# Turning a mixture slot's rows by a 32x32 block transpose on VectorE instead of TensorE transposes

**Profiler page.** One profiled execution on the slowest core, in us unless ns is written; L12 is line 12 of the kernel. 1 busy time (PEld: TensorE's weight loads), 2 busy tenths in 40 slices (PEclk: granted clock), 3 DMA queues, 4 the chain that ended last, 5 costly groups with the idle time before them and its releaser, 6 DMA issues.

```text
span 1930.1 us, 51730 instructions
## 1 busy us (share of the span) xinstructions
PE 1876.8 (97%) x14089; PEld 1822.6 (94%) x14090; DVE 1252.7 (65%) x4149; ACT 929.3 (48%) x2557; POOL 970.4 (50%) x1471
## 2 busy tenths in 40 slices
PE   8988999999999999799999999999999999999998
PEld 6658999999999999799999999999999999999998
DVE  5776777877877778655655655655655655556555
ACT  5554555555555555444444444444444444444444
POOL 4888665544444444544444444444444444444444
PEclk9989999999999999899999999999999999999999
DMA  8734433323323233322322322322322322322221
GB/s 283 231 106 142 131 119 109 126 87 121 113 83 119 76 118 114 119 64 62 95 63 63 97 63 63 103 63 67 98 63 67 95 63 69 97 63 79 82 63 48
DMA packets 114051, 187.34 MB, mean 97 GB/s; under 512 B 21723, under 2 KB 88275, under 8 KB 111719
## 3 DMA queue, kind: packets, MB, share of 16 engines
q1 hardware_dynamic: 73943, 106.58, 18.8%
q0 software_dynamic: 39936, 79.95, 12.4%
q10 hardware_dynamic: 144, 0.49, 0.1%
HBM read 113.18 MB, written 77.88 MB: 99 GB/s over the span
## 4 chain that ended last, share of the span: by engine, by line
PE 83%; DVE 6%; issue 5%; POOL 3%; DVEq 1%; ACT 1%; DMA 1%; ACTq 0%; POOLq 0%; SPq 0%
PE bank L1215 26%; PE bank L1216 12%; PE bank L1196 7%; PE bank L1199 7%; PE bank L1200 7%; PE bank L1198 7%; PE bank L1197 7%; POOL rows_of_mixture L1310 2%; PE bank L1059 2%; PE bank L1185 2%; DVE h_l L902 1%; PE bank L1135 1%; PE bank L1186 1%; DVE w1ml L698 1%; DVE w1ll L699 1%
## 5 line engine op out<-in xcount | busy, mean ns | idle before, releaser
L1215 PE MATMUL bank<-w2hl,h_h 128*128 128x384 f32 (+1 forms) x2832 | 862.6, 369 | 10.7 <-DVE h_l L902 8.0
L1216 PE MATMUL bank<-w2hl,h_l 128*128 128x192 f32 (+1 forms) x2832 | 721.2, 255 | 0.0
L594 ACT ACTIVATE h_h<-bank 128x512 fp32r<-128x512 f32 x708 | 423.3, 598 | 301.5 <-PE bank L1200 276.8
L902 DVE SCALAR_TENSOR_TENSOR h_l<-bank,h_h 128x512 fp32r<-128x512 f32 x708 | 478.1, 689 | 126.7 <-ACT h_h L594 79.0
L1215 PEld LDWEIGHTS bank<-w2hl,h_h 128*128 128x128 f32 x2832 | 533.5, 188 | 16.6 <-DVE h_l L902 11.8
L1216 PEld LDWEIGHTS bank<-w2hl,h_l 128*128 128x128 f32 x2832 | 542.6, 192 | 0.0
L1196 PE MATMUL bank<-x_h,w1mh 128*128 128x256 f32 x1416 | 404.0, 285 | 7.1 <-DVE x_h L866 7.1
L1199 PE MATMUL bank<-x_h,w1lh 128*128 128x256 f32 x1416 | 402.3, 284 | 0.0
L1198 PE MATMUL bank<-x_h,w1ml 128*128 128x256 f32 x1416 | 400.6, 283 | 0.0
L1200 PE MATMUL bank<-x_h,w1ll 128*128 128x256 f32 x1416 | 399.9, 282 | 0.0
L1197 PE MATMUL bank<-x_l,w1mh 128*128 128x256 f32 x1416 | 399.1, 282 | 0.0
(11 more groups left out here) (207 smaller groups left out, 2024.1 us busy)
## 6 DMA issues: line engine op xcount, KB each, us to landing
rows<-rows_of_mixture SPq DMA_DIRECT2D x179, 208.0 KB
raw<-in_w_of_both SPq DMA_DIRECT2D x18, 1024.0 KB
raw<-in_w_of_both SPq DMA_DIRECT2D x18, 768.0 KB
out<-zeros SPq DMA_DIRECT2D x61, 192.0 KB
x_in<-in_x SPq DMA_DIRECT2D x15, 768.0 KB
raw<-in_moe_w_turned SPq DMA_DIRECT2D x8, 768.0 KB
rows_of_mixture<-pad_rows SPq DMA_DIRECT2D x22, 208.0 KB, 8.9
rows_of_mixture<-x_in,pos POOLq DMA_INDIRECT x248
```

Of the source, the lines that this page charges most:

```text
L594: nc.scalar.activation(h_h[:, 2 * p:2 * p + 2, :].rearrange("p c t -> p (c t)"), bank[1 + p][:], ACT.Relu).then_inc(hh_ready[m], 1)
L902: V.scalar_tensor_tensor(h_l[:, 2 * p:2 * p + 2, :].rearrange("p c t -> p (c t)"), bank[1 + p][:], 0.0, h_h[:, 2 * p:2 * p + 2, :].rearran ...
L1215: T.matmul(dst, h_h[:, c, tok], both, start=(c == 0), stop=False)
L1216: last = T.matmul(bank[5 + a][:, 0:width], h_l[:, c, tok], w2hl[:, c, 0:width], start=False, stop=(c == F // P - 1))
```

**Starting point.**

| what | value |
|---|---|
| median time of three runs | 1928.93 us |
| profiled execution's span | 1930.1 us |
| TensorE busy (matmul) | 1876.8 us, 97% |
| VectorE busy | 1252.7 us, 65% |
| ScalarE busy | 929.3 us, 48% |
| GpSimd busy | 970.4 us, 50% |
| DMA | 187.34 MB in 114051 packets |

**Task.**

```python
x = _attn_ref(...)                      # 14336 x 192
# mixture 1: one expert per token
for e in range(E):
    mask = expert_idx == e
    h = np.maximum(x[mask] @ w1[e], 0.0)        # 192 -> 1024
    out[mask] = gate_w[mask, None] * (h @ w2[e])  # 1024 -> 192
# mixture 2: two experts per token, logits with noise
for e in range(E):
    for k in range(2):
        mask = top2[:, k] == e
        h = np.maximum(x[mask] @ w1[e], 0.0)
        out[mask] += top2_w[mask, k, None] * (h @ w2[e])
```

**Patch.**

`load_rows` loads only the 16 bookkeeping columns, with tokens 2p and 2p+1 on partition p. A new `load_blocks` loads x in blocks of 32 tokens by 32 columns, in four transfers of 32 partitions each: quadrant j of the partitions gets column block j and, below it, block 4 or 5 (the lower 64 columns, twice). VectorE turns all 16 blocks of a slot in one `transpose` after the third of four evictions, and SyncE refills the block buffer as soon as that is done. The split of x reads the turned tile in SBUF: one ScalarE copy, one VectorE subtraction. The lower 64 columns now stand twice in x, and their weights have the high part in partitions 0 to 63 and the low part in 64 to 127 of one tile (`w1s`), so that the five products of layer 1 stay five. ScalarE's `pair_low` and TensorE's `transpose_rows` are gone.

```diff
+Q = 32
+QUADS = P // Q
...
-                    sp_.dma_start(rows[:, :, 0:ROW], rows_dram[m][bass.ds(r, SLOT), :].rearrange("(a p) w -> p a w", p=P)
+                def load_blocks(r):
+                    six = rows_dram[m][bass.ds(r, SLOT), META:ROW].rearrange("(t k) (b w) -> t k b w", t=Q, w=Q)
+                    for j in range(QUADS):
+                        low = QUADS + j % 2
+                        sp_.dma_start(blocks[j * Q:(j + 1) * Q], six[:, :, j:low + 1:low - j, :]).then_inc(blocks_loaded[m], 16)
...
+                    sp_.dma_start(rows[:], rows_dram[m][bass.ds(r, SLOT), 0:META].rearrange("(p a) w -> p a w", a=SUBS)
...
-                            until((xt2_done[m], start + j + 1),
-                                  (captured[m], start + j + 1))
+                            until((x_turned[m], start + j + 1))
+                            load_blocks(row_of(e, (E - 1) * CAP) + j * SLOT + SLOT)
+                            until((captured[m], start + j + 1))
                             load_rows(row_of(e, (E - 1) * CAP) + j * SLOT + SLOT)
...
-                nc.scalar.activation(w1mh[:, f], raw1m[:, f], ACT.Copy)
-                nc.scalar.activation(w1lh[:, f], raw1l[:, f], ACT.Copy).then_inc(w1h_ready, 1)
+                nc.scalar.activation(w1hs[:, :, f], raw1[:, :, f], ACT.Copy).then_inc(w1h_ready, 1)
...
-                V.tensor_tensor(w1ll[:, f], raw1l[:, f], w1lh[:, f], ALU.subtract).then_inc(w1_ready, 1)
+                V.tensor_tensor(w1s[DL:P, f], raw1l[DL:P, f], w1s[DL:P, f], ALU.subtract).then_inc(w1_ready, 1)
...
+                    act.wait_ge(x_turned[m], s + 1)
+                    nc.scalar.activation(x_hl[:, 0], turned[:], ACT.Copy).then_inc(xh_ready[m], 1)
...
+                def turn_x(s):
+                    dve.wait_ge(blocks_loaded[m], 16 * QUADS * s + 16 * QUADS)
+                    V.transpose(turned[:].rearrange("p b (a t k) -> p k a b t", a=SUBS, t=Q),
+                                blocks[:].rearrange("p (k a) b w -> p k a b w", a=SUBS)).then_inc(x_turned[m], 1)
...
-                    V.tensor_tensor(x_l[:], bank[0][:, 0:SLOT], x_h[:, 0:SLOT], ALU.subtract)
-                    for a in range(SUBS):
-                        own, other = slice(a * DL, (a + 1) * DL), slice((1 - a) * DL, (2 - a) * DL)
-                        cols = slice(SLOT + a * P, SLOT + (a + 1) * P)
-                        last = V.tensor_tensor(x_h[other, cols], bank[0][own, SLOT:SLOT + P], x_h[own, cols], ALU.subtract)
-                    last.then_inc(xl_ready[m], 1)
+                    V.tensor_tensor(x_hl[:, 1], turned[:], x_hl[:, 0], ALU.subtract).then_inc(xl_ready[m], 1)
...
                         relu_l(s, p)
+                        if p == PAIRS - 2:
+                            turn_x(s + 1)
...
-                def transpose_rows(s):
-                    pe.wait_ge(rows_ready[m], s + 1)
-                    pe.wait_ge(xl_ready[m], s)
-                    for a in range(SUBS):
-                        T.transpose(bank[0][:, a * P:(a + 1) * P], rows[:, a, META:META + DM], ident[:])
-                    T.transpose(bank[0][:, SLOT:SLOT + P], low_pair[:], ident[:]).then_inc(xt2_done[m], 1)
...
+                        T.matmul(dst, w1mh[:, f], x_hl[:, 0, 0, :], start=True, stop=False)
+                        T.matmul(dst, w1ml[:, f], x_hl[:, 0, 0, :], start=False, stop=False)
+                        T.matmul(dst, w1s[:, f], x_hl[:, 0, 1, :], start=False, stop=False)
+                        if (p, i) == (0, 0):
+                            pe.wait_ge(xl_ready[m], s + 1)
+                        T.matmul(dst, w1mh[:, f], x_hl[:, 1, 0, :], start=False, stop=False)
+                        last = T.matmul(dst, w1s[:, f], x_hl[:, 1, 1, :], start=False, stop=True)
```

More of the change, by code:

```diff
@@ L180, in attention_and_two_mixtures @@
         raw2 = sb("raw2", [P, F // P, D])
-        w1mh, w1ml = sb("w1mh", [P, F], f32r), sb("w1ml", [P, F], f32r)
-        w1lh, w1ll = sb("w1lh", [P, F], f32r), sb("w1ll", [P, F], f32r)
+        w1hs, w1ml = sb("w1hs", [P, 2, F], f32r), sb("w1ml", [P, F], f32r)
+        w1mh, w1s = w1hs[:, 0, :], w1hs[:, 1, :]
         w2hl = sb("w2hl", [P, F // P, 2 * WY], f32r)
[L184 to L187, removed]
+        rows = sb("rows", [P, SUBS, META])
+        blocks = sb("blocks", [P, SLOT // Q, 2, Q])
+        turned = sb("turned", [P, 2, SLOT])
+        x_hl = sb("x_hl", [P, 2, 2, SLOT], f32r)
         h_h, h_l = sb("h_h", [P, F // P, SLOT], f32r), sb("h_l", [P, F // P, SLOT], f32r)
@@ L243, in attention_and_two_mixtures @@
         w1_ready, w2_ready = sem("w1_ready"), sem("w2_ready")
-        rows_loaded, rows_ready, xt2_done, xh_ready, xl_ready = two("rows_loaded"), two("rows_ready"), two("xt2_done"), two("xh_ready"), two("xl_ready")
+        rows_loaded, blocks_loaded, x_turned, xh_ready, xl_ready = two("rows_loaded"), two("blocks_loaded"), two("x_turned"), two("xh_ready"), two("xl_ready")
         l1_done, hh_ready, hl_ready, l2_done = two("l1_done"), two("hh_ready"), two("hl_ready"), two("l2_done")
@@ L366, in _ @@
                     until((scattered2[0], ((sooner + 1) // 2 + missing) * SENT), (scattered2[1], (sooner // 2 + missing) * SENT),
-                          (captured[0], first_total + 1))
+                          (captured[0], first_total + 1), (x_turned[0], first_total + 1))
+                load_blocks(0)
                 load_rows(0)
@@ L412, in _ @@
                             until((padded[m], 16 * e + 16 + 16 * m),
-                                  (xt2_done[m], start + j + 1),
-                                  (captured[m], start + j + 1))
+                                  (x_turned[m], start + j + 1))
+                            load_blocks(row_of(e + 1, E * CAP))
+                            until((captured[m], start + j + 1))
                             load_rows(row_of(e + 1, E * CAP))
@@ L430, in _ @@
                 first_total = total = total_of(sp_, m)
-                until((rows_loaded[m], 16 * total + 16))
+                until((rows_loaded[m], 16 * total + 16), (blocks_loaded[m], 16 * QUADS * total + 16 * QUADS))
         @block.scalar
@@ L561, in _ @@
             for m in range(2):
[L562 to L565, removed]
                 def split_x(s):
-                    act.wait_ge(xt2_done[m], s + 1)
-                    nc.scalar.activation(x_h[:, 0:SLOT], bank[0][:, 0:SLOT], ACT.Copy)
-                    for a in range(SUBS):
-                        own = slice(a * DL, (a + 1) * DL)
-                        last = nc.scalar.activation(x_h[own, SLOT + a * P:SLOT + (a + 1) * P], bank[0][own, SLOT:SLOT + P], ACT.Copy)
-                    last.then_inc(xh_ready[m], 1)
+                    act.wait_ge(x_turned[m], s + 1)
+                    nc.scalar.activation(x_hl[:, 0], turned[:], ACT.Copy).then_inc(xh_ready[m], 1)
                 width = WY if m == 0 else D
@@ L589, in capture @@
                     act.wait_ge(weight_now[0], s)
+                    act.wait_ge(rows_loaded[0], 16 * s + 16)
                     nc.scalar.activation(meta_n[:], rows[:, :, 0:META], ACT.Copy).then_inc(captured[0], 1)
@@ L623, in body @@
                             softplus(s)
-                        if p == 1:
-                            pair_low(s + 1)
                         if p == 2 and m == 0:
@@ L640, in body @@
                         split_w2_h(PART0[m] + e + 1, PAIRS - 1)
-                pair_low(0)
                 split_x(0)
@@ L996, in body @@
                     assert link.n == STEPS, link.n
+                turn_x(0)
                 split_x(0)
@@ L1179, in _ @@
                     T.matmul(bank[6][:, 0:E], ones_b[0:TILE, :], seen[:, :, CHUNK], start=True, stop=True).then_inc(counted[m], 1)
-                def transpose_rows(s):
-                    pe.wait_ge(rows_ready[m], s + 1)
-                    pe.wait_ge(xl_ready[m], s)
-                    for a in range(SUBS):
-                        T.transpose(bank[0][:, a * P:(a + 1) * P], rows[:, a, META:META + DM], ident[:])
-                    T.transpose(bank[0][:, SLOT:SLOT + P], low_pair[:], ident[:]).then_inc(xt2_done[m], 1)
                 def layer1(s, e, p):
                     if p == 0:
-                        pe.wait_ge(xl_ready[m], s + 1)
+                        pe.wait_ge(xh_ready[m], s + 1)
                     pe.wait_ge(w1_ready, PAIRS * (PART0[m] + e) + p + 1)
@@ L1233, in second_half @@
                 def second_half(s, e):
-                    transpose_rows(s + 1)
                     for p in range(PAIRS):
@@ L1238, in second_half @@
                             second_ranks(s)
-                transpose_rows(0)
                 for p in range(PAIRS):
```

**Estimate beforehand.** TensorE was taken to bound the two mixtures. 1929 us less 59 for the transposes plus 15 in charges gave 1885, taken as 1878 because VectorE's extra work should mostly hide; range 1862 to 1935 us.

**Effect.** Faster: a run takes 0.61% less time than it did.

The changed kernel took 1916.72 us (median of four, 1915.53 to 1917.41) against 1928.57 us (the kernel before, now the median of four): a ratio of 0.9939, 95% interval 0.9926 to 0.9952. It is faster by 12 us, where 1929 - 1878 = 51 were forecast. The profiled execution spans 1915.4 us.

The account below looks back on a forecast made before the run.

Parts of the forecast that it names:

- the loss that the prediction feared: Load of x: if short packets cost 78 ns, a slot takes over 11 us, about 2130 us in all; slower given 0.21.
- The gain on TensorE: Between layer 1 and layer 2: removing three transposes saves 0.33 us per slot, 59 us over 179 slots.
- VectorE's share: VectorE per slot: gains a transpose and a subtraction, up to 0.7 us each, loses 1.0 us; up to 0.4 us more.
- charged 5 us for the whole kernel: VectorE's evictions: only the last eviction's low part comes later, by the transpose; charged 5 us.
- should mostly hide: VectorE's extra work in the slots: expected to mostly hide, so 1878 us was taken instead of 1885.
- The transpose was estimated: VectorE, each slot: up to 0.7 us, from the 128x512 low part of an eviction (688 ns).
- The risk that was named: Load of x per slot: 2048 packets of 128 B at 45 ns take 5.8 us, fitting under the 9.7 us slot.
- the bad case: Load of x: at 78 ns per packet the blocks alone take 10 us, the kernel about 2130 us; slower given 0.21.
- The 10 us charged for the load: The two starts and the slots with weight loads: 10 us added to the forecast.

**Why the prediction was wrong.**

The time lay inside the range of 1862 to 1935 us, but the gain was 12 us where 51 were forecast. That it lay inside is luck as far as the reason goes: the loss came from VectorE, while the loss that the prediction feared was the load's.

**The gain on TensorE was right.** The prediction took the three transposes of a slot, 0.33 us in the chain, as wholly on the path that sets the end. Ordinary slots fell from 10.04 to 9.73 us in mixture 1 and from 9.68 to 9.36 us in mixture 2; over 139 such slots that is 44.6 us.

**The step that failed is VectorE's share.** The prediction gave VectorE 0.4 us more per slot, pointed to 291 busy us of 500 in mixture 2, charged 5 us for the whole kernel, and then took 7 us off its sum because this work "should mostly hide". The size per slot was near: from start to start it was 0.5 us. Wrong was that it hides everywhere. The busy share is an average over mostly ordinary slots of one mixture. Where one expert's slots end and the next one's begin, VectorE also splits the new weights: in mixture 1 it then works almost without a pause, and in mixture 2 it does so from the first eviction to the split of x. The main cause of the small result is that the change put more work on VectorE in just these slots: an expert's last slot and the next one's first took 24.01 us together instead of 21.63 in mixture 1, and 21.57 instead of 20.45 in mixture 2. Over the 14 such pairs that is 24.5 us lost, where the forecast had 0.33 us gained in each of their 28 slots, 9 us.

That VectorE's work is what is paid there was shown from both sides. With the transpose cut to a quarter in mixture 2, 1.38 us less per pair, the pair fell by 1.44 us, and by nothing in mixture 1, which kept the whole transpose. With the transpose done twice, some 1.9 us more per pair, the pairs rose by 1.89 us in mixture 1 and by 2.23 us in mixture 2 (1.7 to 1.8 us in four of its seven pairs), and ordinary slots of mixture 2 by nothing. In mixture 1 less work was tried only with a cheaper weight split, 0.6 us less per pair: its pairs fell by 0.56 us.

**Two terms were too small.** The transpose was estimated at up to 0.7 us from another 128x512 operation, and took 1.09 us (0.94 us until the next operation started). And the prediction did not price the new form of the weight split at all: with the low columns' subtraction in place on 64 of 128 partitions, operations follow each other 0.43 to 0.45 us apart instead of 0.34, 0.8 us more in each last slot. With this operation made full-width into a tile of its own, the pairs fell by 0.56 and 0.46 us. The kernel took 1901.5 us then, though half of that further gain came from ordinary slots, through faster matmuls whose reason was not found.

**The place and the clock are not the cause.** The page of the changed kernel invites the reading that the transpose delays the marks for which the rank matmuls wait (17.4 us in mixture 1), and that the falls of TensorE's clock to half after such waits do the rest. With the transpose moved behind the marks, that wait fell to 5.6 us, the wait for the evictions' low parts rose from 12.1 to 24.1 us, and in the last slot around 440 us the two came to 1.49 us both times. That kernel took 1917.2 us, no less than before the move. As to the clock, the five pairs of mixture 1 in which it fell took 24.06 us and the two in which it stayed full 23.90 us, and in mixture 2 the pairs lost time at a granted clock of 1.00.

**The risk that was named did not come.** The blocks' load was priced at 45 ns for each of 2048 short packets, and at 78 ns for the bad case. A packet of that queue took 20 ns on average, and VectorE waited for blocks 9.2 us in the whole kernel. The 10 us charged for the load at the two starts and in the slots with weight loads had the wrong reason in the latter: cutting VectorE's transpose, with the load as it was, took the loss away in mixture 2. The start, the first slots, the passage between the mixtures and the end cost 5.5 us more.

What remains open is why a pair in mixture 1 lost 2.4 us, where VectorE's work in it grew by 1.8 us from start to start; by the comparison above the falls of the clock account for no more than some 0.2 us of the rest.

The Trainium skill (VectorE: DVE Perf Modes, The three transpose paths) gives 311 ns for VectorE's block transpose of 128x128 in bf16; here 128x128 in float32 took 400 ns and 128x512 1.09 us. The Trainium skill (Vector Engine (DVE) Microarchitecture Reference, The reshape front-end and per-opcode configuration) says that the transposing array sustains one element per cycle and lane, which at the 0.96 GHz that the Trainium skill gives (VectorE: DVE Perf Modes, Specifications) would be about 1.04 ns per column, an estimate. The trace does not agree for this operation: (1089 - 400) / 384 = 1.8 ns per column. Its output is strided, four floats from one element to the next, and no run here has a dense one, so whether the array or the output sets that pace is open.

**What to carry to other kernels.**

Before work is moved from a full engine to one that is busy for 65% of the span (VectorE here), look at that engine's timeline in the few slots where extra work falls on it (weight changes, the passage between stages); the room in ordinary slots does not help there. When two waits of the full engine have the same slow engine behind them, moving an operation between them only moves the wait; less work on the slow engine is what shortens the slot. And an operation's price is the time from its start to the start of the next one, which depends on how both are written: here a half-width, in-place subtraction cost more than the full-width one it replaced.

**What the runs showed of the hardware.**

- A load of 2048 pieces of 128 B per slot held VectorE up by 9.2 us in the whole kernel: the hardware queue moved 451991 packets in 29.4% of the DMA engines' time, 20 ns each, while 832 B packets and weight loads together had taken 78 ns each.
- VectorE's transpose of 32x32 blocks in float32, with output strided over the tokens, took 400 ns for 128x128 and 1.09 us for 128x512; the operation behind the larger one started 0.94 us after it.
- Two full-width 128x256 subtractions of VectorE started 0.34 us apart though each is listed with 0.42 us; where the second one had 64 partitions and its output in place, 0.43 us. The kernel before had half-width subtractions of x that were not in place, and they did not overlap either: the first started 0.43 us after a full-width one of 0.42 us, and two of 0.29 us took 0.59 us. So writing in place is not needed for the loss of overlap; what is was not tried.
- After waits of 1.07 and 0.42 us within a slot the granted clock of TensorE fell to half for 3.4 us; the matmuls of 256 columns then started 0.21 us apart instead of 0.12. With waits of 0.15 and 1.34 us, in the kernel with the transpose moved, the clock at the same expert change stayed full. Such falls hardly lengthened the pairs of slots that waited for VectorE (24.06 us with one, 23.90 without).
